# A delta-rule kernel: the product with the triangular inverse as four 32x32 products instead of one block-diagonal 128x128

## Chip, cores, metric

The kernel runs on one core of a Trainium2 chip. The metric is the device time of one launch in microseconds (us), the median of several runs.

## What is computed

Three layers run one after the other; the change sits in the first, a linear attention with the delta rule (4 batches, 8 heads, 768 tokens, head size 48). For each of the 32 batch-head pairs a 48x48 state is carried over the tokens:

```
for t in range(S):
    y[:, :, t] = q_t @ state
    v_old = k_t @ state
    state = state + beta_t * outer(k_t, v_t - v_old)
```

Its output, as 3072 rows of 384, goes through a mixture of 8 experts that picks one expert for each row (w1 to 1024, ReLU, w2 back, times the gate), and then through a dense layer 384 to 2048 to 384 with x * sigmoid(x).

## The kernel before

The tokens are cut into 24 chunks of 32 (C = 32, NC = 24). Within a chunk the recurrence is a unit lower triangular system; the kernel inverts its 32x32 matrix for every head and chunk and multiplies the residual R = v - k @ state by it. Every fp16 operand is held as a high and a low part, and every product is three matmuls (high-high, high-low, low-high; THREE in the code).

The 128 partitions hold four groups of heads (HQ = 4) with 32 tokens each, `rows(hh)` being the 32 partitions of group hh. In the free dimension there are eight units (G = 8), worked in two halves (h = 0, 1) of four units (HU = 4). So one unit is four heads, 32 partitions each.

The inverses of four chunks at a time (IB = 4) are made by GpSimd (`inversion`), scaled and transposed back by VectorE (`turn_out`, lines 1064 and 1068), and cast to two fp16 parts, the high one by ScalarE (`cast_t`, line 744), the low one by VectorE (line 1072). This gives T16, which is compact: for each unit, partition group hh holds the 32x32 inverse of its own head. TensorE's product of line 481 contracts over all 128 partitions, so `expand_t(c)` (line 1082, VectorE) copies the four 32x32 blocks of each unit onto the diagonal of a 128x128 tile, TB16, whose other entries GpSimd zeroed once at the start (line 1391). It is four copies for each chunk, 96 in all.

Each engine has its own instruction order, written out by hand, and semaphores between them. For chunk c the work around the change is:

- TensorE: `state_products` (line 470) for both halves; products that prepare a chunk seven ahead (`gram`, line 455; only up to chunk 16); `updates(c, 0)` (line 481); a gram; `updates(c, 1)`; a gram; `add_to_state` (line 490), transposes for a later chunk (line 444), `outputs` (line 503). `updates(c, 1)` waits for `low_u(c, 0)`, since both halves share a bank of PSUM. In chunks 17 to 23, where there is nothing left to prepare, router steps take the free places (`logit_step`: transposes of line 529, products of line 517); four a chunk in chunks 17 to 20, two in 21 and 22, one in 23. In chunks 17 to 20 one stands before `updates(c, 0)` and one right behind `updates(c, 1)`.
- VectorE: residuals (line 1099) and their low parts (line 1105), `low_u` (line 1112) for the result of each update, and between `low_u(c, 0)` and `low_u(c, 1)` the `expand_t` of the next chunk if that is in the same block of four. At a block boundary, and before chunk 0, `expand_t` stands instead right behind line 1072 and ahead of the next chunk's first residual.
- ScalarE: `cast_r`, a copy out of PSUM (line 708), `cast_u` (line 756) which reads the result of `updates`, and then a long row of other casts and copies (lines 775, 708, 761, 730, 737, 720, 769, 782, 717).

Of the kernel before, what the change touches and what calls it, by code (L numbers as in the profile page):

```python
# [6 lines left out]
F16 = mybir.dt.float16  # L7
I32 = mybir.dt.int32
ALU = mybir.AluOpType
# [3 lines left out]
B, H, S, D = 4, 8, 768, 48  # L13
E, DM, F, FF = 8, 384, 1024, 2048
P = 128
C = 32
N = B * S
HQ = P // C
G = B * H // HQ
GB = H // HQ  # L20
NC = S // C
# [10 lines left out]
HU = G // 2  # L32
IB = P // HQ // G
# [15 lines left out]
rows = lambda hh: slice(hh * C, hh * C + C)  # L49
# [3 lines left out]
ch = lambda c, h: 2 * c + h + 1  # L53
# [56 lines left out]
class Sems:  # L110
    def __init__(self, nc, ctx):
        new = lambda name: ctx.enter_context(nc.semaphore(name))
        ring = lambda name, n: [new(f"{name}{i}") for i in range(n)]
        self.consts, self.iota_mm, self.iota_sb, self.zero_k, self.zeros = map(new, ("consts", "iota_mm", "iota_sb", "zero_k", "zeros"))
        self.k_load, self.q_load, self.sq_load = ring("k_load", NS), ring("q_load", NS), ring("sq_load", IB)
        self.v_load, self.x_store = ring("v_load", 2), ring("x_store", 2)
        self.stage_load, self.parts_store = ring("stage_load", 2), ring("parts_store", 2)
        self.beta_load, self.wg_load = new("beta_load"), new("wg_load")
        self.x_load = ring("x_load", NT)
        self.sq_mul, self.sq_sum, self.root, self.norm_step, self.inv_norm = map(new, ("sq_mul", "sq_sum", "root", "norm_step", "inv_norm"))  # L120
        self.k_norm, self.k_hi, self.k_lo = map(new, ("k_norm", "k_hi", "k_lo"))
        self.k_tr, self.q_tr, self.l_hi, self.gram, self.prep_empty = map(new, ("k_tr", "q_tr", "l_hi", "gram", "prep_empty"))
        self.a_copied, self.p_hi, self.p_lo = map(new, ("a_copied", "p_hi", "p_lo"))
        self.a_turned, self.a_scaled, self.t_step, self.t_scaled, self.t_turned = map(new, ("a_turned", "a_scaled", "t_step", "t_scaled", "t_turned"))
        self.prod_done = new("prod_done")
        self.t_hi, self.t_lo, self.t_wide = map(new, ("t_hi", "t_lo", "t_wide"))
        self.ks, self.r32, self.r_hi, self.r_lo, self.tr = map(new, ("ks", "r32", "r_hi", "r_lo", "tr"))
        self.u_hi, self.u_lo, self.ku, self.s_hi, self.s_lo = map(new, ("u_hi", "u_lo", "ku", "s_hi", "s_lo"))
        self.pu, self.y_out = map(new, ("pu", "y_out"))
        self.w_scaled, self.w_hi, self.w_lo_dve, self.w_lo_pool = map(new, ("w_scaled", "w_hi", "w_lo_dve", "w_lo_pool"))  # L130
        self.x_turned, self.xt_act, self.xt_dve, self.logits = map(new, ("x_turned", "xt_act", "xt_dve", "logits"))
        self.route, self.shifted, self.expd, self.keep_set, self.counts = map(new, ("route", "shifted", "expd", "keep_set", "counts"))
        self.slots, self.pos, self.ids, self.ids_mm, self.token = map(new, ("slots", "pos", "ids", "ids_mm", "token"))
        self.w1_load, self.w2_load = ring("w1_load", NW), ring("w2_load", NW)
        self.xs_load, self.ys_store = ring("xs_load", 3), ring("ys_store", 2)
        self.xs_turned, self.xs_hi, self.xs_lo = map(new, ("xs_turned", "xs_hi", "xs_lo"))
        self.l1, self.l2, self.h_hi, self.h_lo, self.ys_out = map(new, ("l1", "l2", "h_hi", "h_lo", "ys_out"))
        self.f_load, self.f_hi, self.f_lo = map(new, ("f_load", "f_hi", "f_lo"))
        self.xg_load, self.o_store = ring("xg_load", 2), ring("o_store", 2)
        self.xg_gated, self.xg_turned, self.xt_hi, self.xt_lo = map(new, ("xg_gated", "xg_turned", "xt_hi", "xt_lo"))  # L140
        self.up, self.sig, self.silu, self.g_hi, self.g_lo, self.down, self.o_out = map(new, ("up", "sig", "silu", "g_hi", "g_lo", "down", "o_out"))


class Tensors:
    def __init__(self, nc, ctx):
# [12 lines left out]
        with ExitStack() as att:  # L158
            sb = lambda name, shape, dt=F32: att.enter_context(nc.sbuf_tensor(name, shape, dt))
            self.K_in = sb("K_in", [P, NS, G, 2, D])  # L160
            self.Q_in = sb("Q_in", [P, NS, G, 2, D])
            self.A_st = sb("A_st", [P, C, IB * G])
            self.A_inst = sb("A_inst", [P, C, C])
            self.T_inst = sb("T_inst", [P, C, C])
            self.T_st = self.A_inst
            self.K_sq = sb("K_sq", [P, IB * G, D])
            self.wg = sb("wg", [P, KD, E])
            self.x_homes = [x[:].rearrange("p n g s d -> p (n g s d)")[:, i * DM:(i + 1) * DM] for x in (self.Q_in, self.K_in) for i in range(8)]
            self.XT = self.K_sq[:].rearrange("p u d -> p (u d)")
            self.V_in = sb("V_in", [P, 2, G, D])  # L170
            self.norm = sb("norm", [P, 4, IB * G])
            self.inv_norm = sb("inv_norm", [P, 2, IB * G])
            self.K16 = sb("K16", [P, LEAD, 2, G, D2], F16)
            self.L16 = sb("L16", [D2, LEAD, 2, G, 4, 2 * C], F16)
            self.P_sb = sb("P_sb", [P, G, 2, C])
            self.P16 = sb("P16", [P, 1 + LEAD * 2 * (G + 1), 2 * C], F16)
            self.beta_inst = sb("beta_inst", [P, NI, C])
            self.prod = sb("prod", [P, 17 * 16])
            self.T16 = sb("T16", [P, 2, IB * G, C], F16)
            self.TB16 = sb("TB16", [P, 2, 2, G, P], F16)  # L180
            self.S16 = sb("S16", [D2, 2, 2, HU * 2, D], F16)
            self.R_sb = sb("R_sb", [P, 2, HU, D])
            self.R16 = sb("R16", [P, 2, 2, HU, D], F16)
            self.U16 = sb("U16", [P, 2, 2, HU, 2, D], F16)
            self.Y_sb = sb("Y_sb", [P, 2, G, D])
            self.stage = sb("stage", [P, 2, PC])
            self.parts = sb("parts", [P, 2, 2, PC], F16)
# [229 lines left out]
def tensor_program(pe, t, s):  # L417
    w = Waits(pe)
# [54 lines left out]

    def updates(c, h):
        w.wait_ge(s.r_lo, ch(c, h))
        w.wait_ge(s.t_wide, HQ * (c + 1))
        if h:
            w.wait_ge(s.u_lo, 2 * ch(c, 0))
        for a in range(HU):
            for i, (pt, pr) in enumerate(THREE):  # L480
                m = pe.matmul(u_bank[:, (h * HU + a) * D:(h * HU + a + 1) * D], t.TB16[:, c % 2, pt, h * HU + a],  # L481
                              t.R16[:, h, pr, a], start=i == 0, stop=i == 2)
        m.then_inc(s.tr, 1)

    def add_to_state(c, h):
# [203 lines left out]
def scalar_program(act, dram, t, s):  # L689
    w = Waits(act)  # L690
# [48 lines left out]
    def cast_t(n):  # L739
        for u in range(0, IB * G, G):  # L740
            w.wait_ge(s.t_turned, 4 * n + 4)
            if n:
                w.wait_ge(s.t_wide, HQ * IB * n)
            act.copy(t.T16[:, 0, u:u + G], t.T_st[:, :, u:u + G].rearrange("p i u -> p u i")).then_inc(s.t_hi, 1)
            yield

    def cast_r(c, h):
# [229 lines left out]
def vector_program(dve, t, s):  # L977
# [82 lines left out]
    def turn_out(n):  # L1060
# [8 lines left out]
            yield  # L1069
        for q, u in enumerate(range(0, IB * G, G)):  # L1070
            w.wait_ge(s.t_hi, IB * n + q + 1)
            dve.tensor_tensor(t.T16[:, 1, u:u + G], t.T_st[:, :, u:u + G].rearrange("p i u -> p u i"), t.T16[:, 0, u:u + G], ALU.subtract).then_inc(s.t_lo, 1)
            yield

    def expand_t(c):
        at = (c % IB) * G
        w.wait_ge(s.t_lo, IB * (c // IB + 1))
        w.wait_ge(s.zeros, 5)
        if c >= 2:
            w.wait_ge(s.tr, ch(c - 2, 1))  # L1080
        for hh in range(HQ):
            dve.tensor_copy(t.TB16[rows(hh), c % 2, :, :, rows(hh)], t.T16[rows(hh), :, at:at + G]).then_inc(s.t_wide, 1)

    def low_k(c):
        w.wait_ge(s.k_hi, c + 1)
# [80 lines left out]
    empty(TURN["q", LEAD - 1, 1])  # L1166
    low_p(LEAD - 2, 1)
    advance([turn_out(0)])
    expand_t(0)
    step = 0  # L1170
    for c in range(NC):
        ahead, grams = c + LEAD < NC, c + LEAD - 1 < NC
        early = c + 1 < NC and c % IB < IB - 1
        logits = 4 if NC - LEAD < c < NC - 3 else 2 if c == NC - 3 or c == NC - 2 else 1 if c == NC - 1 else 0
        if c + LEAD <= NC:
            convert_low(LEAD + c - 1)
# [19 lines left out]
        if logits == 4:  # L1196
            logit_step(step)
            step += 1
        if early:
            expand_t(c + 1)  # L1200
        low_u(c, 1)
        if grams:
            empty(TURN["g", c + LEAD - 1, 1, 0])
# [27 lines left out]
            empty(TURN["q", c + LEAD, 0])  # L1231
            empty(TURN["q", c + LEAD, 1])
        advance(side)
        if c + 1 < NC and not early:
            expand_t(c + 1)
    while step <= NT:
        logit_step(step)
        step += 1
# [136 lines left out]
def gpsimd_program(pool, dram, t, s):  # L1375
# [9 lines left out]
        pool.affine_select(out=t.causal[rows(hh), :], in_=t.ones[rows(hh), 0:C], compare_op=ALU.is_gt, fill=0.0, base=0,  # L1385
                           pattern=[[1, C]], channel_multiplier=-1).then_inc(s.consts, 1)
    w.wait_ge(s.consts, 6)
    for i, x in enumerate((t.Q_in[:], t.S16[:], t.U16[:], t.P16[:, 0::G + 1], t.TB16[:])):
        if i:
            w.wait_ge(s.zeros, i)  # L1390
        pool.memset(x, 0.0).then_inc(s.zeros, 1)
# [139 lines left out]
```

## Time and profile before

| what | value |
|---|---|
| time, median of 3 runs | 1374.7 us (1370.26 to 1377.68) |
| the profiled execution's own time | 1378.82 us |
| its span, first to last instruction | 1377.1 us |
| instructions in it | 25810 |
| TensorE busy over the span | 1045.6 us, 76% |
| VectorE busy | 674.6 us, 49% |
| ScalarE busy | 583.9 us, 42% |
| GpSimd busy | 368.6 us, 27% |

The chunk loop begins at about 161 us of the span and its last update ends at about 621 us; before it lies the preparation, after it routing, the experts (about 660 to 960 us) and the dense layer. A row names the engine (PE TensorE, PEld its weight loads, DVE VectorE, ACT ScalarE, POOL GpSimd), the line of the kernel, the output and inputs, their shapes and how many instructions are merged in it. Matmuls overlap one another, so the busy time of a group is shorter than the number times the mean.

### The profile page before, as it was taken

Reading aid. Unit: us, or ns where it says so; the run is one execution under the profiler, and the core shown is the slowest. Engines: PE = TensorE matmul, PEld = TensorE weight load, DVE = VectorE, ACT = ScalarE, POOL = GpSimd, SP = SyncE. Lnnn points to the kernel's source line nnn. Section 1 sums busy time; section 2 is a strip of 40 time slices with the busy share of each in tenths; the row PEclk is TensorE's granted clock in tenths of the full one; section 3 lists DMA queues with packets and bytes.
Section 4 is the critical chain, followed back from the end, with each engine's and each line's share of the span. In section 5 each row is a group of like instructions: output and inputs, shape, how many; then the busy total and the mean of one; then the engine's idle time right before and its main releaser. Section 6 shows DMA issues by size and latency. Waiting matters only on the chain.

```text
span 1377.1 us, 25810 instructions
## 1 busy us (share of the span) xinstructions
PE 1045.6 (76%) x10397; PEld 773.6 (56%) x10397; DVE 674.6 (49%) x1285; ACT 583.9 (42%) x1185; POOL 368.6 (27%) x500
## 2 busy tenths in 40 slices
PE   2355367576675756774798998995989999999998
PEld 2345356475565646773677776784435454546455
DVE  4566687887878774665223222222551515151500
ACT  1566557576585764452123222221541414151410
POOL 5018568474685628000110110102110101000000
PEclk9556667566666765565799999997999999999999
DMA  5664345444444335454476785632000101000000
GB/s 94 156 178 121 110 101 143 131 96 119 109 118 120 96 112 174 139 156 139 167 277 247 286 323 210 234 153 64 23 23 18 30 18 29 18 6 18 6 18 29
DMA packets 187432, 158.70 MB, mean 115 GB/s; under 512 B 137313, under 2 KB 169953, under 8 KB 182833
## 3 DMA queue, kind: packets, MB, share of 16 engines
q1 hardware_dynamic: 176784, 133.85, 32.1%
q0 software_dynamic: 3520, 10.82, 2.8%
q10 hardware_dynamic: 7008, 12.39, 2.5%
q8 instruction: 82, 1.34, 0.4%
q14 instruction: 38, 0.30, 0.1%
HBM read 163.49 MB, written 40.70 MB: 148 GB/s over the span
## 4 chain that ended last, share of the span: by engine, by line
PE 46%; ACT 19%; DVE 18%; DMA 5%; issue 5%; SPq 3%; POOL 3%; ACTq 0%; DVEq 0%; POOLq 0%
PE bank L672 14%; PE bank L659 12%; PE bank L629 8%; PE bank L619 6%; ACT A_st L708 3%; DMA f_stage<-in_moe_w_out 3%; ACT stage L775 2%; DVE parts L1127 2%; DVE R_sb L1099 2%; ACT parts L782 2%; ACT Y_sb L769 2%; DVE L L1008 1%; PE bank L517 1%; DVE U L1112 1%; ACT L L720 1%
## 5 line engine op out<-in xcount | busy, mean ns | idle before, releaser
L659 PE MATMUL bank<-xT,WI 128*128 128x512 f16 x864 | 197.3, 393 | 8.6 <-DVE xT L1351 8.6
L672 PE MATMUL bank<-WO,gT 128*128 128x384 f16 x1152 | 188.0, 326 | 0.0
L455 PE MATMUL bank<-L 96*128 96x128 f16 x1152 | 127.7, 301 | 40.1 <-DVE L L1008 20.2
L672 PEld LDWEIGHTS bank<-WO,gT 128*128 128x128 f16 x1152 | 112.7, 98 | 75.0
L659 PEld LDWEIGHTS bank<-xT,WI 128*128 128x128 f16 x864 | 86.4, 101 | 118.1 <-issue 15.2
L629 PE MATMUL bank<-W,hT 128*128 128x384 f16 x744 | 130.9, 334 | 15.6 <-DVE hT L1334 15.3
L455 PEld LDWEIGHTS bank<-L 96*128 96x128 f16 x1152 | 113.2, 141 | 45.1 <-DVE L L1008 24.0
L1412 POOL TENSOR_TENSOR prod<-A_inst,T_inst 128x31 f32<-128x31 f32 (+15 forms) x186 | 106.3, 571 | 102.9 <-DVE A_inst L1056 89.8
L619 PE MATMUL bank<-xsT,W 128*128 128x128 f16 x2232 | 130.9, 220 | 0.5 <-DVE xsT L1324 0.5
L619 PEld LDWEIGHTS bank<-xsT,W 128*128 128x128 f16 x2232 | 128.3, 98 | 1.5 <-DVE xsT L1324 0.9
L1415 POOL TENSOR_TENSOR T_inst<-T_inst,prod 128x31 f32<-128x31 f32 (+15 forms) x186 | 118.5, 637 | 14.6
L629 PEld LDWEIGHTS bank<-W,hT 128*128 128x128 f16 x744 | 72.9, 100 | 64.2 <-DVE hT L1334 16.5
L481 PE MATMUL bank<-R,TB 128*128 128x48 f16 x576 | 30.6, 212 | 100.3 <-DVE R L1105 64.6
L1362 DVE TENSOR_TENSOR gT<-g,gT 128x512 f16<-128x512 f32 x96 | 66.5, 692 | 65.7 <-ACT gT L955 65.7
L1461 POOL DMA_INDIRECT xs_in<-x_rows,token_i x31 | 29.5, 951 | 243.7 <-PE bank L600 217.8
L955 ACT CAST gT<-g 128x512 f16<-128x512 f32 x96 | 59.3, 618 | 81.2 <-DVE g L1360 81.2
L481 PEld LDWEIGHTS bank<-R,TB 128*128 128x128 f16 x576 | 25.9, 115 | 109.3 <-DVE R L1105 74.5
L963 ACT ACTIVATE o_sb<-bank 128x384 f32<-128x384 f32 x24 | 11.8, 491 | 165.5 <-PE bank L672 165.5
L1476 POOL DMA_INDIRECT xg<-y_sorted,pos_i x24 | 22.8, 952 | 215.6 <-PE bank L646 166.3
L708 ACT COPY A_st<-bank 32x128 f32<-32x128 f32 x192 | 70.6, 368 | 13.6 <-PE bank L455 10.2
L1360 DVE TENSOR_TENSOR g<-bank,sig 128x512 f32<-128x512 f32 x96 | 65.7, 684 | 21.3 <-ACT sig L951 21.3
L444 PE MATMUL bank<-ident,K_in 128*96 128x128 f32 x192 | 40.4, 351 | 44.1 <-DVE P_sb L1001 31.5
(147 smaller groups left out, 1648.8 us busy)
## 6 DMA issues: line engine op xcount, KB each, us to landing
W<-w_parts SPq DMA_DIRECT2D x62, 1536.0 KB
stage<-in_moe_w SPq DMA_DIRECT2D x32, 768.0 KB, 5.5
w_parts<-parts SPq DMA_DIRECT2D x64, 384.0 KB, 3.0
y_sorted<-ys ACTq DMA_DIRECT2D x31, 192.0 KB, 3.4
K_sq<-in_k SPq DMA_DIRECT2D x96, 48.0 KB, 2.3
K_in<-in_k SPq DMA_DIRECT2D x96, 48.0 KB, 2.0
Q_in<-in_q SPq DMA_DIRECT2D x96, 48.0 KB, 2.1
V_in<-in_v SPq DMA_DIRECT2D x96, 48.0 KB, 2.1
```

Of the source, the lines that this page charges most:

```text
L455: m = pe.matmul(b[:, a * P:(a + 1) * P], l16[:, pk, g0 + a, odd * P:(odd + 1) * P], l16[:, pq, g0 + a, odd * P:(odd + 1) * P], start=i == ...
L481: m = pe.matmul(u_bank[:, (h * HU + a) * D:(h * HU + a + 1) * D], t.TB16[:, c % 2, pt, h * HU + a], t.R16[:, h, pr, a], start=i == 0, stop ...
L619: m = pe.matmul(b[:, f_ * P:(f_ + 1) * P], t.w1h(j, pw)[:, kd, fi * P:(fi + 1) * P], t.xsT[:, j % 2, px, kd * P:(kd + 1) * P], start=(kd = ...
L629: m = pe.matmul(b[:, 0:DM], t.hT[:, j % 2, ph, fi * P:(fi + 1) * P], t.w2h(j, pw)[:, fi, :], start=(fi == 0 and i == 0), stop=(fi == KF - ...
L659: m = pe.matmul(b[:], wi[:, pw, kd, fi * P:(fi + 1) * P], t.xT[:, n % 2, px, kd], start=(kd == 0 and x == 0), stop=(kd == KD - 1 and x == 2))
L672: m = pe.matmul(b[:, 0:DM], t.gT[:, n % 2, pg, fi, a * P:(a + 1) * P], wo[:, pw, fi, :], start=(fi == 0 and x == 0), stop=(fi == KFF - 1 a ...
L708: act.copy(t.A_st[rows(hh), :, at:at + HU].rearrange("p j u -> p u j"), view[rows(hh), :, hh]).then_inc(s.a_copied, 1)
L955: act.copy(t.gT[:, n % 2, 0, fi], t.g32[:, i % 2]).then_inc(s.g_hi, 1)
L1360: dve.tensor_tensor(t.g32[:, i % 2], bank[2 + i % 3][:], t.sig[:, i % 2], ALU.mult).then_inc(s.silu, 1)
L1362: dve.tensor_tensor(t.gT[:, n % 2, 1, fi], t.g32[:, i % 2], t.gT[:, n % 2, 0, fi], ALU.subtract).then_inc(s.g_lo, 1)
L1412: pool.tensor_tensor(pr, t.A_inst[:, j, j + 1:].unsqueeze(2).to_broadcast([P, r, m]), t.T_inst[:, j, 0:m].unsqueeze(1).to_broadcast([P, r, ...
L1415: pool.tensor_tensor(t.T_inst[:, j + 1:, 0:m], t.T_inst[:, j + 1:, 0:m], pr, ALU.add).then_inc(s.t_step, 1)
```

## The change

`updates` no longer reads TB16. For each of the three part pairs it issues four matmuls, one for each partition group: a 32x32 stationary tile, taken from T16 at the group's partitions, times the 32 rows of R at the same partitions, into the same 32 partitions of the result. `expand_t`, TB16, its zeroing and the semaphore t_wide are gone. T16 gets a second buffer, since the products now read it during the whole block, and `cast_t` waits for the last update of the block before the previous one where it waited for the expansions of the previous one.

```diff
-            self.T16 = sb("T16", [P, 2, IB * G, C], F16)
-            self.TB16 = sb("TB16", [P, 2, 2, G, P], F16)
+            self.T16 = sb("T16", [P, 2, 2, IB * G, C], F16)
...
     def updates(c, h):
         w.wait_ge(s.r_lo, ch(c, h))
-        w.wait_ge(s.t_wide, HQ * (c + 1))
+        w.wait_ge(s.t_lo, IB * (c // IB + 1))
         if h:
             w.wait_ge(s.u_lo, 2 * ch(c, 0))
         for a in range(HU):
             for i, (pt, pr) in enumerate(THREE):
-                m = pe.matmul(u_bank[:, (h * HU + a) * D:(h * HU + a + 1) * D], t.TB16[:, c % 2, pt, h * HU + a],
-                              t.R16[:, h, pr, a], start=i == 0, stop=i == 2)
+                for hh in range(HQ):
+                    m = pe.matmul(u_bank[rows(hh), (h * HU + a) * D:(h * HU + a + 1) * D], t.T16[rows(hh), c // IB % 2, pt, c % IB * G + h * HU + a],
+                                  t.R16[rows(hh), h, pr, a], start=i == 0, stop=i == 2)
         m.then_inc(s.tr, 1)
...
     def cast_t(n):
         for u in range(0, IB * G, G):
             w.wait_ge(s.t_turned, 4 * n + 4)
-            if n:
-                w.wait_ge(s.t_wide, HQ * IB * n)
-            act.copy(t.T16[:, 0, u:u + G], t.T_st[:, :, u:u + G].rearrange("p i u -> p u i")).then_inc(s.t_hi, 1)
+            if n >= 2:
+                w.wait_ge(s.tr, ch(IB * (n - 1) - 1, 1))
+            act.copy(t.T16[:, n % 2, 0, u:u + G], t.T_st[:, :, u:u + G].rearrange("p i u -> p u i")).then_inc(s.t_hi, 1)
             yield
...
-            dve.tensor_tensor(t.T16[:, 1, u:u + G], t.T_st[:, :, u:u + G].rearrange("p i u -> p u i"), t.T16[:, 0, u:u + G], ALU.subtract).then_inc(s.t_lo, 1)
+            dve.tensor_tensor(t.T16[:, n % 2, 1, u:u + G], t.T_st[:, :, u:u + G].rearrange("p i u -> p u i"), t.T16[:, n % 2, 0, u:u + G], ALU.subtract).then_inc(s.t_lo, 1)
             yield
-
-    def expand_t(c):
-        at = (c % IB) * G
-        w.wait_ge(s.t_lo, IB * (c // IB + 1))
-        w.wait_ge(s.zeros, 5)
-        if c >= 2:
-            w.wait_ge(s.tr, ch(c - 2, 1))
-        for hh in range(HQ):
-            dve.tensor_copy(t.TB16[rows(hh), c % 2, :, :, rows(hh)], t.T16[rows(hh), :, at:at + G]).then_inc(s.t_wide, 1)
...
-    expand_t(0)
...
-        if early:
-            expand_t(c + 1)
...
-        if c + 1 < NC and not early:
-            expand_t(c + 1)
...
-    for i, x in enumerate((t.Q_in[:], t.S16[:], t.U16[:], t.P16[:, 0::G + 1], t.TB16[:])):
+    for i, x in enumerate((t.Q_in[:], t.S16[:], t.U16[:], t.P16[:, 0::G + 1])):
```

## Rows read from the trace of the kernel before

**Rows 1.** Busy time by stretch: chunks 0 to 16, chunks 17 to 23.

```profile
core 0: us, PE busy (x) PEld busy (x) DVE busy (x) ACT busy (x) POOL busy (x), PEclk, DMA share, GB/s
163.00:515.00 352.00, 228.52 (x3496) 211.23 (x3496) 280.34 (x596) 237.59 (x541) 207.50 (x290) 0.66 0.42 111
515.00:624.00 109.00, 79.55 (x1097) 76.19 (x1098) 61.89 (x141) 55.11 (x119) 33.14 (x58) 0.56 0.52 153
```

**Rows 2.** Waits in 163 to 515 us: total, times, longest.

```profile
ACT U L756 <- PE bank L481: 16.4, 17, 1.2
```

**Rows 3.** Timeline of chunk 4 (start, duration, engine; idle before in brackets).

```profile
248.44 0.66 PE L481 MATMUL bank<-R,TB 128*128 128x48 f16 x12 [6.09 <-DVE R L1105]
...
250.22 0.67 ACT L756 ACTIVATE U<-bank 64x192 f16<-64x192 f32 x2
...
252.01 0.64 PE L481 MATMUL bank<-R,TB 128*128 128x48 f16 x12 [1.63 <-DVE U L1112]
252.24 1.23 DVE L1082 COPY TB<-T 32x512 f16<-32x512 f16 x4
...
252.69 0.67 ACT L756 ACTIVATE U<-bank 64x192 f16<-64x192 f32 x2 [1.15 <-PE bank L481]
```

**Rows 4.** The chain that ended last, chunk 4 to chunk 5.

```profile
252.01 0.65 PE bank L481 x12
...
269.75 0.37 DVE R_sb L1099
```

**Rows 5.** Timeline of chunks 17 to 19.

```profile
532.05 1.20 PE L490 MATMUL bank<-U,K 128*96 128x96 f16 x12 [1.09 <-DVE U L1112]
...
548.70 1.20 PE L490 MATMUL bank<-U,K 128*96 128x96 f16 x12 [0.34 <-DVE U L1112]
...
557.50 0.69 PE L481 MATMUL bank<-R,TB 128*128 128x48 f16 x12
...
558.22 0.67 ACT L756 ACTIVATE U<-bank 64x192 f16<-64x192 f32 x2
...
559.47 0.64 PE L481 MATMUL bank<-R,TB 128*128 128x48 f16 x12 [1.28 <-DVE U L1112]
...
559.93 1.43 PE L517 MATMUL bank<-wg,K_sq 128*128 128x8 f32 x6
```

**Rows 6.** Timeline, first update of chunk 20 and of chunk 23.

```profile
577.92 0.66 PE L481 MATMUL bank<-R,TB 128*128 128x48 f16 x12 [3.86 <-DVE R L1105]
...
579.29 0.67 ACT L756 ACTIVATE U<-bank 64x192 f16<-64x192 f32 x2
...
618.31 0.66 PE L481 MATMUL bank<-R,TB 128*128 128x48 f16 x12 [0.66 <-DVE R L1105]
...
619.32 0.66 ACT L756 ACTIVATE U<-bank 64x192 f16<-64x192 f32 x2
```

**Rows 7.** Timeline of VectorE at the boundary between chunks 3 and 4.

```profile
245.60 1.24 DVE L1082 COPY TB<-T 32x512 f16<-32x512 f16 x4
246.87 0.73 DVE L1099 SCALAR_TENSOR_TENSOR R_sb<-V_in,bank 64x192 f32<-64x192 f32 x2
```

**Rows 8.** Timeline of GpSimd, its first work behind the zeroing of TB16.

```profile
14.88 1.47 POOL L1398 TENSOR_TENSOR K_in<-K_in,inv_norm 128x768 f32<-128x768 f32 x1 [1.64 <-DVE inv_norm L1043]
```

**Rows 9.** Line 481's durations, then timeline rows at the low and the high clock.

```profile
L481 PE MATMUL bank<-R,TB x576: 182/215/248, 163.0 to 621.1; 128*128 128x48 f16 x192
...
252.01 0.24 PE L481 MATMUL bank<-R,TB 128*128 128x48 f16 x2 [1.63 <-DVE U L1112]
...
200.27 2.12 PE L470 MATMUL bank<-S,L 96*128 96x48 f16 x48
...
176.43 1.38 PE L470 MATMUL bank<-S,L 96*128 96x48 f16 x48
```

**Rows 10.** Busy time in chunk 18, and router products where the clock was high.

```profile
539.50:556.00 16.50, 14.87 (x181) 14.23 (x181) 9.30 (x21) 8.40 (x18) 11.38 (x23) 0.50 0.40 115
...
567.61 0.81 PE L517 MATMUL bank<-wg,K_sq 128*128 128x8 f32 x6
```

More of the change, by code:

```diff
@@ L125, in __init__ @@
         self.prod_done = new("prod_done")
-        self.t_hi, self.t_lo, self.t_wide = map(new, ("t_hi", "t_lo", "t_wide"))
+        self.t_hi, self.t_lo = map(new, ("t_hi", "t_lo"))
         self.ks, self.r32, self.r_hi, self.r_lo, self.tr = map(new, ("ks", "r32", "r_hi", "r_lo", "tr"))
@@ L1172, in vector_program @@
         ahead, grams = c + LEAD < NC, c + LEAD - 1 < NC
-        early = c + 1 < NC and c % IB < IB - 1
         logits = 4 if NC - LEAD < c < NC - 3 else 2 if c == NC - 3 or c == NC - 2 else 1 if c == NC - 1 else 0
```

## The prediction

> **What bounds the kernel now.** I read first the busy time by stretch. In chunks 0 to 16 (163 to 515 us) no engine is full: VectorE is busy 280 of 352 us, ScalarE 238, TensorE 229; in chunks 17 to 23 TensorE leads with 80 of 109 us, at a granted clock of 0.56 [rows 1]. Neither stretch is set by one engine's throughput, so I went to the chain that ended last and to the waits. In a chunk with preparation work the chain runs from VectorE to the second update on TensorE, from there to ScalarE, along ScalarE's row of casts, and over VectorE to the next chunk's residuals [rows 4]. The waits say the same from ScalarE's side: it waits for line 481 in each of the 17 chunks, 16.4 us in all, 1.15 us in chunk 4 [rows 2, 3]. So the second update of a chunk lies on the path, and whatever it gains or loses reaches the next chunk. The first does not: in chunk 4 it ends at 248.44 + 0.66 = 249.10, and ScalarE, busy with other copies, takes its result at 250.22, 1.12 us later [rows 3].
>
> In chunks 17 to 19 that cover is gone. The first update ends at 557.50 + 0.69 = 558.19 and ScalarE takes it at 558.22; the second is followed on TensorE by a router step, without a pause [rows 5]. Both updates are on the path. In chunks 20 to 23 ScalarE takes the first one 0.71 us after its end in chunk 20 and 0.35 us after in chunk 23 [rows 6], about 0.5 us on average, 2.0 us over the four.
>
> **What goes.** The 96 copies of `expand_t`. Most lie beside the path: in chunk 4 the four copies at 252.24 take 1.23 us while ScalarE reads the second update, and ScalarE goes on without them [rows 3]. What that cover is worth is seen where it fails: in chunks 17 and 18 `low_u(c, 1)`, which stands right behind the copies, comes late, and TensorE waits for it 1.09 and 0.34 us ahead of line 490 [rows 5]. At the block boundaries the copies stand in front of the next chunk's first residual, which starts 0.03 us after them: 245.60 to 246.87, so 1.27 us [rows 7]. There are five such boundaries and the start of chunk 0, all with this order in the code: 6 x 1.27 = 7.6 us. Gains: 7.6 + 1.1 + 0.3 = 9.0 us. The zeroing of TB16 costs nothing now: behind it GpSimd waits another 1.64 us for VectorE's norms [rows 8]; that wait grows. The new wait of `cast_t` asks for an update at least four chunks back, and its second buffer moves no other work; I cost both at nothing, since `cast_t` and ScalarE's queue behind it wait for VectorE's transposes anyway.
>
> **What comes.** Each update is 48 products in place of 12, each with its own weight load: 36 x 48 = 1728 more of either over the loop. A product still streams 48 columns. What one more costs is its spacing to the one before. Two prices are in the trace, both for products of 48 columns with a weight load each. With one duration taken off the burst (0.18 us at the high clock, 0.215 at the low, [rows 9]), 48 products in 1.38 us are (1.38 - 0.18) / 47 = 25 ns apart, and 48 in 2.12 us are (2.12 - 0.215) / 47 = 40 ns apart. The second is 48 columns at 1.2 GHz. The first is more than 48 columns at 2.4 GHz, which would be 20 ns; something else holds it, and it holds at the low clock too: in the first products of an update at 252.01, two products take 0.24 us, so the second starts 0.24 - 0.215 = 0.025 us after the first, and only then does the stream of 40 ns set in [rows 9]. So I read 25 ns as the pace at which load and product are handed out.
>
> The 32x32 tiles sit on four different row groups and four different column groups. If these work side by side, the stream no longer binds and the pace does: 48 x 25 = 1.20 us against 12 x 40 = 0.48 now, 0.72 us more (0.90 at the high clock). If they don't, each streams its 48 columns alone: 48 x 40 = 1.92, 1.44 us more. Bounds further out: nothing, if four tiles go out in the slot of one; and 48 x 0.215 - 0.48 = 9.8 us, if no two tiles overlap at all, against which every row of overlapping products speaks. I take 0.72 us: the first two products of 252.01 are the row that is nearest, as there the stream does not bind yet.
>
> Sum over the chunks: the second update of chunks 0 to 16, 17 x 0.72 = 12.2 us; the first is hidden, as 0.72 is under 1.12. Both in 17 to 19: 6 x 0.72 = 4.3. Both in 20 to 23: 8 x 0.72 - 2.0 = 3.8. Together 20.3 us.
>
> Then the change between whole-array and tiled products. The trace has no tiled product; from below it costs nothing, from above one product's full duration, 0.21 us, as if the array had to run empty. In chunks 0 to 16 TensorE is idle before the second update (1.63 us, [rows 3]), and what it does next is not ScalarE's next need. It shows in the updates of 17 to 23 with TensorE work right before or behind: about 12 places, 0 to 2.5 us; I take the middle, 1.3. The Trainium skill, "TensorEngine Tiling (Array Packing)", section "Tiling Modes", states that changing the tiling mode drains the engine; by it the upper end would hold, 1.2 us more than I take, and no run here shows it yet.
>
> Net: 20.3 + 1.3 - 9.0 = 12.6 us. On the profiled execution (1378.8 us) that is 1391.4; it lies 4.1 us above the median of the runs shown, so I put the change on the median: 1374.7 + 12.6 = 1387 us. 31 of the 48 updates count in the sum, so each 10 ns of spacing is worth 31 x 0.48 = 15 us. Own range of this case 1381 to 1398: the scatter of the runs (4 us), the switches (2.5 us), and a pace up to 30 ns.
>
> **Rivals.** *The tiles stream one after the other* (40 ns). For it: every burst at the low clock is bound by its stream today [rows 9]. Against it: the tiles share no row or column group. Then 17 x 1.44 + 6 x 1.44 + 8 x 1.44 - 2.0 = 42.6, and 42.6 + 1.3 - 9.0 = 34.9 us; the first updates of chunks 0 to 16 stand out of their cover by up to 1.44 - 1.12 = 0.32, at most 5.4 us more. 1410 to 1415 us.
>
> *Four tiles in the slot of one* (the other side). Then the updates cost what they do now and the gains stay: 1.3 - 9.0 = -7.7, 1367 us, faster. For it: disjoint tiles. Against it: 25 ns between two products is the least that the bursts of rows 9 show. It decides below 16 ns: with 0.29 us more per burst, 27 x 0.29 = 7.8 us eat the gain (the first updates of chunks 20 to 23 being covered). The Trainium skill, "TensorE: Matmul & The Clock Gate", Part 3, has tiles start about 4 ns apart; by it a burst grows by 36 x 4 = 144 ns, an estimate, and the time would be 1374.7 + 27 x 0.144 - 7.7 = 1371 us. The bursts here show 25 ns, though of products in one and the same tile.
>
> *TensorE's clock rises* where it leads. In chunk 18 the granted clock is 0.50 throughout, with TensorE busy 14.87 of 16.5 us; a router step's products take 1.43 us there and 0.81 at the high clock [rows 5, 10]. If longer bursts brought the high clock to chunks 17 to 19, each would lose 14.87 x (1 - 0.81 / 1.43) = 6.4 us; two of them pay for the whole loss, three give 12.6 - 19.3 + 1.1 = -5.6, 1369 us. Against it: an engine that is busy nine tenths of the time already stays at 0.50.
>
> *Loads or drains between tiles are exposed*, spacing above 40 ns: at 70 ns, 48 x 70 - 480 = 2.9 us a burst, over 80 us slower.
>
> **Chances.** Forecast 0.60; stream alone 0.20; four in one slot 0.09; clock 0.05; exposed loads 0.06. The range 1377 to 1414 holds the forecast's case and nearly all of the second, and little of the others: 0.8. A measurement of this kernel can tell about 0.5% (7 us) from no change. Faster by more: half of the four-in-one case and a little of the clock's, 0.06. Within: the rest of these and the low end of the forecast, 0.14. Slower: 0.80.
>
> **What the profile after would show.** The updates as 48 products of 32x32 with a burst of 1.2 + 0.2 us in place of 0.64; ScalarE's wait ahead of line 756 at 1.9 us instead of 1.15; no copies between line 1072 and the residuals, so boundaries 1.27 us shorter; ScalarE's rows in between unchanged; the experts and the dense layer unchanged. It is wrong if the burst is far from 1.4 us, if the wait of ScalarE does not grow by what the burst grows, or if the granted clock in 515 to 624 us leaves 0.56.

## The result and the profile after

The kernel after takes 1365.34 us (median of 6 runs, 1360.91 to 1366.05), the one before, run beside it, 1376.55 (1370.26 to 1381.67). The ratio is 0.991 with a 95% interval of 0.9892 to 0.9928: 9.9 to 14.9 us faster, where I forecast 12.6 us slower. The profiled execution took 1365.99 us, its span is 1364.3 against 1377.1.

The group of line 481 in the list on the profile's page (busy us, mean ns of one, then idle before), and the line's shortest, median and longest duration in ns; they answer to [rows 9]:

```profile
L481 PE MATMUL bank<-R,T 32*32 32x48 f16 x2304 | 31.4, 208 | 95.6 <-DVE R L1096 59.3
```

```profile
L481 PE MATMUL bank<-R,T x2304: 177/210/219, 160.7 to 611.5; 32*32 32x48 f16 x192
```

Four times as many products, each as long as one was (median 210 ns, before 215), and the engine is busy 31.4 us with them. They overlap far more than those of before did. The timeline of chunk 4, for [rows 3] and [rows 7]:

```profile
241.28 2.17 DVE L1072 TENSOR_TENSOR T<-A_inst,T 128x256 f16<-128x256 f32 x4 [0.70 <-ACT T L744]
243.36 0.73 DVE L1090 SCALAR_TENSOR_TENSOR R_sb<-V_in,bank 64x192 f32<-64x192 f32 x2
...
244.93 0.67 PE L481 MATMUL bank<-R,T 32*32 32x48 f16 x48 [4.67 <-DVE R L1096]
...
246.70 0.67 ACT L756 ACTIVATE U<-bank 64x192 f16<-64x192 f32 x2
...
248.49 0.67 PE L481 MATMUL bank<-R,T 32*32 32x48 f16 x48 [1.51 <-DVE U L1103]
...
249.21 0.67 ACT L756 ACTIVATE U<-bank 64x192 f16<-64x192 f32 x2 [1.19 <-PE bank L481]
```

Two things are to be seen. The residual (line 1090) follows the low part of the inverse (line 1072) without a gap: the 1.27 us of copies are gone from the boundary. And a burst of 48 products takes 0.67 us, where one of 12 took 0.64 to 0.66. With one duration off, (0.67 - 0.21) / 47 = 10 ns from one product to the next, on the mean: four tiles start within the 40 ns that one product of the whole array held for itself. The same burst, cut off at 248.58, at 248.60 and at 248.62 us, has 9, 13 and 13 products:

```profile
248.49 0.27 PE L481 MATMUL bank<-R,T 32*32 32x48 f16 x9 [1.51 <-DVE U L1103]
248.49 0.31 PE L481 MATMUL bank<-R,T 32*32 32x48 f16 x13 [1.51 <-DVE U L1103]
248.49 0.31 PE L481 MATMUL bank<-R,T 32*32 32x48 f16 x13 [1.51 <-DVE U L1103]
```

Four start within 20 ns and none in the next 20. In the trace's starts the four of this round lie 5, 2 and 8 ns apart, and the next round begins 25 ns later, 40 ns behind the one before. The second update is still on the path, as the chain shows (for [rows 4]), but ScalarE's wait for it over the 17 chunks grew from 16.4 us [rows 2] to 17.8, by 0.08 us a chunk and not by 0.75:

```profile
248.49 0.69 PE bank L481 x48
249.21 0.32 ACT U L756
```

```profile
ACT U L756 <- PE bank L481: 17.8, 17, 1.6
```

Busy time in chunks 0 to 16 and 17 to 23, for [rows 1]:

```profile
core 0: us, PE busy (x) PEld busy (x) DVE busy (x) ACT busy (x) POOL busy (x), PEclk, DMA share, GB/s
160.70:508.60 347.90, 229.54 (x4720) 211.57 (x4720) 250.65 (x529) 237.31 (x541) 207.02 (x291) 0.67 0.43 114
508.60:614.00 105.40, 82.49 (x1593) 78.86 (x1594) 52.77 (x117) 54.47 (x118) 32.76 (x57) 0.53 0.54 158
```

In chunks 0 to 16 TensorE issues a third more products in the same busy time (229 us), and VectorE is busy 30 us less. In the second stretch the granted clock is 0.53, lower than before.

**Where the time went.** I cut the spans at three points: the first residual of chunk 0, that of chunk 17, and the first product of the experts (line 619); all starts are read from the traces. The kernel before was profiled a second time (run e10 below).

| stretch, us | before | again | after |
|---|---|---|---|
| start to chunk 0 | 161.4 | 160.8 | 159.1 |
| chunks 0 to 16 | 354.0 | 354.8 | 349.4 |
| chunk 17 to the experts | 151.8 | 151.8 | 148.9 |
| together, to the experts | 667.2 | 667.4 | 657.5 |
| experts to the end | 709.9 | 709.7 | 706.7 |

About 9.8 us come from the part that the change touches and 3 from the experts and the dense layer, which it does not touch. In the first part, the boundaries can be read one by one: chunks 3, 7, 11 and 15, from one chunk's first residual to the next, were 24.74, 24.74, 23.91 and 22.56 us long and are 23.46, 23.36, 22.66 and 21.40.

### The profile page after: what moved, and what is told of

Same layout as the page of the kernel before. It is cut to its first block, busy times and chain, and to the rows that moved or that the text cites. A ratio compares the mean times of both kernels' runs of the same rounds, so it can differ in the third digit from the quotient of the medians.

```text
span 1364.3 us, 29140 instructions
## 1 busy us (share of the span) xinstructions
PE 1047.6 (77%) x12125; PEld 774.2 (57%) x12125; DVE 633.2 (46%) x1189; ACT 583.5 (43%) x1185; POOL 363.9 (27%) x499
## 4 chain that ended last, share of the span: by engine, by line
PE 48%; ACT 19%; DVE 17%; DMA 5%; issue 4%; SPq 3%; POOL 3%; ACTq 0%; DVEq 0%; POOLq 0%
PE bank L672 14%; PE bank L659 12%; PE bank L629 8%; PE bank L619 7%; ACT A_st L708 3%; ACT stage L775 2%; ACT parts L782 2%; DVE parts L1118 2%; DVE R_sb L1090 2%; DMA f_stage<-in_moe_w_out 2%; ACT Y_sb L769 2%; PE bank L517 2%; DVE L L1008 1%; PE bank L481 1%; ACT L L720 1%
## 5 line engine op out<-in xcount | busy, mean ns | idle before, releaser
L454 PE MATMUL bank<-L 96*128 96x128 f16 x1152 | 122.0, 292 | 44.3 <-DVE L L1008 23.2
L659 PEld LDWEIGHTS bank<-xT,WI 128*128 128x128 f16 x864 | 86.4, 101 | 117.4 <-issue 13.8
L629 PE MATMUL bank<-W,hT 128*128 128x384 f16 x744 | 131.4, 335 | 12.5 <-DVE hT L1319 12.5
L454 PEld LDWEIGHTS bank<-L 96*128 96x128 f16 x1152 | 106.8, 136 | 51.8 <-DVE L L1008 27.8
L481 PE MATMUL bank<-R,T 32*32 32x48 f16 x2304 | 31.4, 208 | 95.6 <-DVE R L1096 59.3
L481 PEld LDWEIGHTS bank<-R,T 32*32 32x32 f16 x2304 | 25.8, 109 | 105.9 <-DVE R L1096 69.8
```

What stands on the lines that cost most here:

```text
L454: m = pe.matmul(b[:, a * P:(a + 1) * P], l16[:, pk, g0 + a, odd * P:(odd + 1) * P], l16[:, pq, g0 + a, odd * P:(odd + 1) * P], start=i == ...
L481: m = pe.matmul(u_bank[rows(hh), (h * HU + a) * D:(h * HU + a + 1) * D], t.T16[rows(hh), c // IB % 2, pt, c % IB * G + h * HU + a], t.R16[ ...
L629: m = pe.matmul(b[:, 0:DM], t.hT[:, j % 2, ph, fi * P:(fi + 1) * P], t.w2h(j, pw)[:, fi, :], start=(fi == 0 and i == 0), stop=(fi == KF - ...
L659: m = pe.matmul(b[:], wi[:, pw, kd, fi * P:(fi + 1) * P], t.xT[:, n % 2, px, kd], start=(kd == 0 and x == 0), stop=(kd == KD - 1 and x == 2))
```

## The experiments

Each ratio is to the kernel before, run on the same chip beside it. Edits are against the kernel after, or, where it is said, against the one before.

**e1: the products alone.** The copies stay, in their places, into a tile that nothing reads.

```diff
...
+    def expand_t(c):
+        at = (c % IB) * G
...
+        for hh in range(HQ):
+            dve.tensor_copy(t.TB16[rows(hh), :, :, rows(hh)], t.T16[rows(hh), c // IB % 2, :, at:at + G]).then_inc(s.t_wide, 1)
...
+    expand_t(0)
...
+        if early:
+            expand_t(c + 1)
...
+        if c + 1 < NC and not early:
+            expand_t(c + 1)
...
```

> Tiled products as in the changed kernel, and the 96 copies of expand_t put back at their old places, into a tile that nobody reads. Theory 1 (all of the gain is the copies that stood on the path; four disjoint tiles run in the slot of one product): bursts of 0.67 us, and the time is that of the kernel before plus the switches between whole-array and tiled products, about 12 x 0.13 = 1.6 us: ratio 1.000 to 1.003. Theory 2 (the tiled products themselves, or the clock, bring the gain): the time stays near that of the changed kernel, ratio 0.991 to 0.994.

Measured: 1376.08 us against 1375.91, ratio 0.9997 (0.9979 to 1.0015).

**e2: the copies alone.** Before, with whole-array products, but only the copies for chunks 0 and 1; from chunk 2 on the products use inverses of earlier chunks.

```diff
-        w.wait_ge(s.t_wide, HQ * (c + 1))
+        w.wait_ge(s.t_lo, IB * (c // IB + 1))
+        w.wait_ge(s.t_wide, HQ * min(c + 1, 2))
...
-        if early:
+        if c == 0:
             expand_t(c + 1)
...
-        if c + 1 < NC and not early:
-            expand_t(c + 1)
```

> The kernel before with its whole-array products, but expand_t only for chunks 0 and 1; all later chunks multiply by the inverses of those two (so the values differ). Left out are the copies at the five boundaries (5 x 1.27 = 6.4 us) and the early ones, of which those ahead of chunks 18 and 19 stood on the path (1.1 + 0.3). Theory 1: 7.8 us faster than before or somewhat more, ratio 0.992 to 0.995. Theory 2: no change, 0.998 to 1.001.

Measured: 1363.3, ratio 0.9901 (0.9871 to 0.993). So the copies alone give a gain of this size; the products changed alone are worth nothing that can be told (e1), with bursts of 0.67 us as in the kernel after. A row of e1:

```profile
251.58 0.67 PE L482 MATMUL bank<-R,T 32*32 32x48 f16 x48 [1.52 <-DVE U L1113]
```

The table at the end of this section shows that the nothing of e1 has two parts that cancel.

**e3: the order of the products.** In each unit the three products of one tile stand behind one another, where the four tiles took turns.

```diff
-            for i, (pt, pr) in enumerate(THREE):
-                for hh in range(HQ):
+            for hh in range(HQ):
+                for i, (pt, pr) in enumerate(THREE):
```

> The changed kernel with the two inner loops of updates exchanged: the three products of one head group follow one another on the same 32x32 tile, then the next group. Theory 1 (a tile takes its next product only after 40 ns at the low clock, other tiles at once): a unit takes 4 x (2 x 40 + 5) = 340 ns, a burst 1.36 + 0.2 = 1.5 us, 0.85 us more; by the path as I counted it (31 of 48 bursts less 2.0 us) 24 us more than the changed kernel, about 1390 us, ratio to before 1.010. Theory 2 (small products are handed out 10 ns apart, whatever the tile): burst 0.67 us and the time of the changed kernel, ratio 0.991.

Measured: 1365.95, ratio 0.9918 (0.9887 to 0.9948). In chunk 4:

```profile
245.31 0.71 PE L481 MATMUL bank<-R,T 32*32 32x48 f16 x48 [4.77 <-DVE R L1096]
248.88 0.69 PE L481 MATMUL bank<-R,T 32*32 32x48 f16 x48 [1.48 <-DVE U L1103]
```

The burst grows by 0.02 to 0.04 us. Had each product waited for the one ahead of it in the program, two in three would have kept 40 ns and the burst would be near 1.5 us. So a product that waits for its own tile does not hold up those of other tiles behind it in the program. This is concluded from the length of the burst; the trace does not say which start belongs to which tile.

**e4: which tiles.** All products take weights and residuals from partitions 0 to 31; the four output groups stay. The result is then made of the first heads' inverses and residuals alone.

```diff
-                    m = pe.matmul(u_bank[rows(hh), ...], t.T16[rows(hh), c // IB % 2, pt, c % IB * G + h * HU + a],
-                                  t.R16[rows(hh), h, pr, a], start=i == 0, stop=i == 2)
+                    m = pe.matmul(u_bank[rows(hh), ...], t.T16[rows(0), c // IB % 2, pt, c % IB * G + h * HU + a],
+                                  t.R16[rows(0), h, pr, a], start=i == 0, stop=i == 2)
```

> The changed kernel with all four products of a group read from the first 32 partitions (row group 0), each into its own column group; the values of three groups are thereby wrong. If disjoint row groups are what lets four products share a slot: 40 ns each, bursts of 48 x 40 + 0.2 = 2.1 us, and the time over 1400 us. If different column groups are enough: bursts of 0.67 us.

Measured, in one run: 1363.57 us, and in chunk 4

```profile
244.86 0.66 PE L481 MATMUL bank<-R,T 32*32 32x48 f16 x48 [5.38 <-DVE R L1096]
```

Four column groups are enough; the rows may be shared. The Trainium skill, "TensorE: Matmul & The Clock Gate", Part 3, section "The mechanism", has weight loads overlap running products only where the row group differs. The 0.66 us here, with 48 loads into one row group, do not bear that out.

**e6: one tile's own pace.** The tile of group 0 gets each of its products four times, 84 products in a burst, 48 of them on that one tile.

```diff
-            for i, (pt, pr) in enumerate(THREE):
-                for hh in range(HQ):
+            for i, (pt, pr), hh in [(i, p, 0) for _ in range(4) for i, p in enumerate(THREE)] + [(i, p, hh) for i, p in enumerate(THREE) for hh in (1, 2, 3)]:
+                if True:
```

> The changed kernel with the accumulation of head group 0 done four times over (each overwrites the last), the other three once: 84 products a burst, 48 of them on one 32x32 tile. Theory by tile (a tile takes a product every 40 ns at the low clock, tiles work side by side): 48 x 40 + 0.2 = 2.1 us a burst, 1.44 us more; as in the case of streams one after the other, 43 to 48 us over the changed kernel, about 1410 us, ratio 1.024 to 1.028. Theory by hand-out (small products leave about 9 ns apart, whatever the tile): 84 x 9 + 0.2 = 0.95 us, about 0.3 us more, 7 us over the changed kernel, ratio 0.996.

Measured: 1412.24, ratio 1.0246 (1.0213 to 1.028).

```profile
251.30 2.10 PE L481 MATMUL bank<-R,T 32*32 32x48 f16 x84 [4.67 <-DVE R L1096]
```

The burst follows the 48 of the one tile, (2.10 - 0.21) / 47 = 40 ns apart, and the other 36 hide beside them. So a tile has the slot that the whole array had, and the four run theirs at once. The 33.9 us lost against before are near what the prediction had for its rival with serial streams (34.9), which is the same lengthening of the burst. In the profile, 33.3 us of the loss lie ahead of the experts. Against the kernel after, chunks 0 to 16 grow by 29.1 us, where the prediction's count of bursts gives 17 x 1.44 + 5.4 = 29.9, and chunk 17 to the experts by 13.8, where it gives 6 x 1.44 + 8 x 1.44 - 2.0 = 18.2.

**e5: twice the products on every tile.** Each group of three is issued twice over, the second starting the sum afresh.

```diff
-            for i, (pt, pr) in enumerate(THREE):
+            for i, (pt, pr) in enumerate(2 * THREE):
...
-                                  t.R16[rows(hh), h, pr, a], start=i == 0, stop=i == 2)
+                                  t.R16[rows(hh), h, pr, a], start=i % 3 == 0, stop=i % 3 == 2)
```

> The changed kernel with every accumulation of updates done twice (the second overwrites the first), 96 products a burst in place of 48, spread evenly over the four tiles. It tests the count of bursts on the path with a known price. If a tile takes a product every 40 ns, a burst grows by 12 x 40 = 480 ns to 1.15 us; with 31 of 48 bursts on the path less 2.0 us of cover that is 12.9 us over the changed kernel, about 1378 us, ratio to before about 1.001. If all 48 bursts counted it would be 23 us, ratio 1.009; if only the second ones 11.5.

Measured: 1394.27, ratio 1.0121 (1.0086 to 1.0156), some 16 us above what I expected. Most bursts take 1.15 us as they should. Eight of the 48 take 1.44 to 3.6, and TensorE then waits for nothing that the trace shows:

```profile
187.89 1.02 PE L481 MATMUL bank<-R,T 32*32 32x48 f16 x84 [1.05 <-DVE U L1103]
191.18 0.31 PE L481 MATMUL bank<-R,T 32*32 32x48 f16 x12 [2.27 <-issue]
```

The burst stops after 84 products and goes on 2.27 us later. TensorE stops like this in other lines too: in the chunk loop 8.8 us in all ahead of line 481, 1.9 ahead of line 454, 3.7, in one stop, ahead of line 490, and 0.6 elsewhere; the kernel after has none over 0.2 us. That is 15.0 us, and in this profile the experts start 25.0 us later than in the kernel after, where 12.9 were expected. So the run is no clean test of the count of bursts, which it was made for.

The queue that fetches instructions moved 82 packets before, 95 after and 113 here. A packet of 16384 bytes was under way during this stop (from 188.97 us, for 0.92) and during the two others of over 2 us; in the shorter ones there was none, or only its end. That it is the supply of instructions that ran out is argued from this; no run varied it alone. In the kernel after the bursts all lie between 0.53 and 0.67 us, so it cost nothing there.

**e7: the zeroing of the tile.** After, with GpSimd zeroing 2 x 128x2048 values that nothing reads, in the place of the old zeroing.

```diff
+            self.TB16 = sb("TB16", [P, 2, G, P], F16)
...
-    for i, x in enumerate((t.Q_in[:], t.S16[:], t.U16[:], t.P16[:, 0::G + 1])):
+    for i, x in enumerate((t.Q_in[:], t.S16[:], t.U16[:], t.P16[:, 0::G + 1], t.TB16[:], t.TB16[:])):
```

> The changed kernel with GpSimd's zeroing of TB16 put back (3.5 us, in two pieces over a tile half as large, as both buffers don't fit). If that zeroing holds VectorE up while it runs, the instruction of line 1026 takes about 1.3 us again in place of 0.18 and the chunk loop starts about 1 us later than in the changed kernel (160.1 us after the start of the profile in place of 159.0). If the 1 us was scatter: 0.18 and 159.0.

Measured, in one run: 1364.23 us; chunk 0 begins at 159.05, in the kernel after at 159.14. It costs nothing, but not for want of an effect. Rows of e7, then of after:

```profile
9.73 3.67 POOL L1377 MEMSET TB<- 128x2048 f16 x2
...
12.02 1.42 DVE L1027 TENSOR_SCALAR norm<-norm 128x32 f32<-128x32 f32 x1 [0.30 <-ACT norm L725]
```

```profile
11.96 0.18 DVE L1026 TENSOR_SCALAR norm<-norm 128x32 f32<-128x32 f32 x1 [0.29 <-ACT norm L724]
```

While GpSimd zeroes, a small instruction of VectorE takes 1.42 us in place of 0.18, and it ends just as the zeroing does (13.40 and 13.44). The norms come 1.3 us later, and the 145 us of preparation that follow take that up.

**e8 and e11: the two kinds of copies.** Against before: of the expansions (four copies each) e8 leaves out all but one of those ahead of `low_u(c, 1)`, 17 of them, e11 the five at block boundaries; the products then use older inverses.

```diff
...
-        if early:
+        if c == 0:
             expand_t(c + 1)
```

> The kernel before with whole-array products, without 17 of the 18 copies that stand between low_u(c, 0) and low_u(c, 1); chunks not at the head of a block then multiply by the inverse of an earlier chunk (values differ). The copies at the boundaries stay. As I counted: 1.1 + 0.3 = 1.4 us faster, ratio 0.999. If the early copies also hold other engines up in every chunk, 3 us or more, ratio 0.998 or less.

```diff
...
-        if c + 1 < NC and not early:
-            expand_t(c + 1)
```

> The kernel before without the copies at the five block boundaries (chunks 4, 8, 12, 16, 20 multiply by the inverse of two chunks earlier, so values differ); those ahead of chunk 0 and the 18 early ones stay. By my count 5 x 1.27 = 6.4 us faster, ratio 0.9954. If the copies at the boundaries were covered by another wait: 1.000.

Measured: e8 1371.15, ratio 0.9941 (0.9921 to 0.996); e11 1368.44, ratio 0.9915 (0.9891 to 0.994). By its ratio e8 falls where the expectation put early copies that hold other engines up in every chunk. Its profile does not bear that out: chunks 0 to 16 take 354.8 us, as they do before (354.0 and 354.8). **e10: before once more**, with no edit.

> The kernel before, unchanged, run as a candidate: ratio 1.000, and a second profile of it. If the 3 us by which its first profile is longer in the experts stage (299.0 us from the first product of the experts to the first of the dense layer, against 296.6 in the changed kernel) belong to the kernel, they are there again; if they are scatter, this profile lies between 294 and 299 like the others.

Measured: 1377.2 against 1377.39, ratio 0.9991 (0.9973 to 1.0009). By the stretch that the expectation names this does not decide: 297.8 us, between 299.0 and 296.6. To the end of the span it is there again: 709.7 from the first product of the experts, 709.9 in the first profile, 706.7 in the kernel after.

**e9: a further step.** With the copies gone, an update needs only its own chunk's part of the inverse. After, with the cast and the low part of one chunk at the boundary and those of the other three inside the next chunk.

```diff
-        w.wait_ge(s.t_lo, IB * (c // IB + 1))
+        w.wait_ge(s.t_lo, c + 1)
...
-        for q, u in enumerate(range(0, IB * G, G)):
+        yield from low_t(n, 0, 1)
...
+        if c % IB == 0:
+            side.append(low_t(c // IB, 1, IB))
```

> The changed kernel, but updates of a chunk waits only for the eight units of T16 that it reads: at a block boundary one cast (line 744) and one low part (line 1072) are made ahead of the next chunk, the other three of each inside it, in gaps where ScalarE and VectorE wait today. The boundary loses three low parts, 3 x 0.54 = 1.6 us, six times (chunk 0 too): 9.8 us under the changed kernel if the gaps hold them, ratio to before about 0.984. Rival: the three casts push the casts of the residual or of the first update back by what the boundary gains: no faster than the changed kernel, ratio 0.991.

Measured: 1362.45, ratio 0.9898 (0.9873 to 0.9922): not to be told from the kernel after, though in its profile the experts start at 654.9 us in place of 657.5, 2.1 of it by an earlier chunk 0. VectorE at the boundary of chunks 3 and 4, and at the end of chunk 4:

```profile
241.28 0.59 DVE L1080 TENSOR_TENSOR T<-A_inst,T 128x256 f16<-128x256 f32 x1 [0.69 <-ACT T L744]
241.79 0.73 DVE L1098 SCALAR_TENSOR_TENSOR R_sb<-V_in,bank 64x192 f32<-64x192 f32 x2
...
263.07 3.35 DVE L1126 TENSOR_TENSOR parts<-stage,parts 128x768 f16<-128x768 f32 x2
266.35 0.73 DVE L1098 SCALAR_TENSOR_TENSOR R_sb<-V_in,bank 64x192 f32<-64x192 f32 x2
```

The residual starts 1.57 us sooner at the boundary (243.36 - 241.79), but chunk 4 is now 24.56 us long (266.35 - 241.79) in place of 22.51. Its end is set by VectorE's row of work there, and the three parts that were moved have joined that row or pushed other work into it.

**The stretches of all that.** Difference to the second profile of before, in us, read as in the table above, each from one profiled execution:

| stretch | e1 products | e8 early copies | e11 boundary copies | e2 both copies | after |
|---|---|---|---|---|---|
| to the experts | +2.1 | -1.4 | -8.7 | -9.2 | -9.9 |
| experts to the end | -3.1 | -3.3 | 0.0 | -3.5 | -3.0 |

Up to the experts the parts add up: e8 and e11 give -10.1, e2 -9.2. What breaks the sum is the second row, which has two values. It also hides what the products cost in e1, which is level only since its 2.1 us are given back in the experts. The rest of the difference that e8's runs show (8 us by its ratio) is not in its profiled execution, which took 1374.16 us and so 3 more than their median.

What goes with the second row can be seen. ScalarE's waits for its loads of dense-layer weights during the experts (total, times, longest), before and after:

```profile
ACT WO L903 <- DMA f_stage<-in_moe_w_out: 6.4, 2, 4.2
```

```profile
ACT WO L903 <- DMA f_stage<-in_moe_w_out: 4.7, 1, 4.7
```

Such a load is late twice in before, in e10 and in e11, and once in the other ten profiles. ScalarE's cast of it stands in one row with the casts of the hidden layer that TensorE needs: TensorE's wait ahead of line 629 is 15.3 us in before and 12.5 after. What makes it one or two is open. It is not the time at which the experts start, as e1 starts them at 669.5 us, later than before, and has one; not the copies alone, as e1 has them all; not the products alone, as e2 and e8 have the old ones. The three profiles with two late loads are those with both the old products and the early copies, which none of the other ten has, so the two together are not ruled out. Nor is chance: the runs of before alone lie up to 11 us apart (1370.26 to 1381.67).

## Why the prediction was wrong

The step that failed is "So I read 25 ns as the pace at which load and product are handed out", and with it "I take 0.72 us". The rows it rested on were of products that share one tile, the whole array; they tell how soon that tile takes its next product, and nothing of another tile. Measured are 10 ns between products of four tiles, and 40 between those of one (e6). A burst grew by at most 0.03 us at the low clock (0.64 to 0.67; first updates had 0.66 to 0.69 before) and by 0.07 at the high (0.46 to 0.53). Of the 20.3 us in the sum, about 31 x 0.03 = 0.9 came, an estimate.

What happened is the rival of four tiles in the slot of one, with 1367 us; its sum had no term for the bursts. I gave it 0.09, because 25 ns was the least that the rows showed; that was evidence about one tile only, as the prediction itself said when it set 25 ns beside a rule with 4. That rule, the Trainium skill's "TensorE: Matmul & The Clock Gate", Part 3, with some 4 ns between the starts of tiles, gave 1371. The trace agrees with the rule: in the round of four read above the starts lie 5, 2 and 8 ns apart, 5 on the mean. The estimate failed in how I used it: it added 4 ns to the burst of before for each of 36 more products, but the starts of a round fall into the 40 ns of one slot, which the burst of before had spent already.

**The copies at the boundaries:** 1.27 us each, predicted. The four measured chunks lost 1.28, 1.38, 1.25 and 1.16, and chunk 0 starts 1.7 to 2.3 us sooner, of which 1.26 was the expansion ahead of it. e11 gives 8.7 for five, where five times 1.27 are 6.4: its boundaries are 1.35 to 2.0 us shorter than those of e10. Why some lose more than the copies lasted was not followed up.

**The early copies:** 1.4 predicted, 1.4 in e8 up to the experts, and that is luck. Nothing in chunks 0 to 16 is right. But chunk 17 is 1.43 us shorter, not 1.09, and chunk 18 is 1.47 shorter, not 0.34, with a granted clock of 0.59 in place of 0.50; and chunks 20 and 21 are 2.1 us longer, also by the clock (below).

**A load in chunk 17** is in none of the prediction's terms. Ahead of `updates(17, 0)` TensorE waits for a load of Q_in that its first router step needs. Before and after:

```profile
522.79 0.87 PE L529 MATMUL bank<-ident,Q_in 128*128 128x128 f32 x3 [9.20 <-DMA Q_in<-x_rows]
```

```profile
514.23 0.87 PE L529 MATMUL bank<-ident,Q_in 128*128 128x128 f32 x3 [7.45 <-DMA Q_in<-x_rows]
```

The wait is 9.0 to 9.3 us in all five profiles with the old products and 7.1 to 8.0 in all eight with the tiled ones. So about 1.7 us of what the kernel after gains ahead of the experts come neither from a copy nor from a shorter burst. SyncE issues the load sooner there (3.0 us behind the chunk's first residual, 4.8 before); why is open.

**Which bursts count:** 31 of 48 fits e6 in chunks 0 to 16 (29.1 us, 29.9 counted) and gives too much from chunk 17 on (13.8, 18.2 counted). **The switches:** 1.3 taken. e1's 2.1 us hold them, but also 0.9 for the bursts, 2.4 of the clock (below) and a chunk 17 that is 1.4 shorter, with the earlier load, so they can't be had from it. On single places the line after a tiled burst starts 0.13 us later than after an untiled one: line 517 follows 0.46 us behind the burst's start in [rows 5] and 0.59 here:

```profile
533.41 0.67 PE L481 MATMUL bank<-R,T 32*32 32x48 f16 x48 [1.36 <-DVE U L1103]
534.00 1.45 PE L517 MATMUL bank<-wg,K_sq 128*128 128x8 f32 x6
```

By their modelled ends, line 517 starts 0.08 us ahead of the end of the burst, and 0.18 before; so the change costs some 0.1 us at such a place and not the 0.21 of a whole product; at 12 places that would be 1.2 to 1.6, an estimate. The Trainium skill ("TensorEngine Tiling (Array Packing)", section "Key Properties") states that such a change drains the engine; with modelled ends the trace does not show whether the array ran empty.

**The zeroing:** nothing, right; but it reached VectorE, which the prediction did not see. **The second buffer and the new wait:** nothing, right: line 744 waits for VectorE's transposes alone, 17.9 us in all (19.3 before), and never for line 481. **The clock:** taken as unchanged, with a rise as a rival; it rose in chunk 18 and fell in chunks 20 and 21. Windows of chunks 18, 20 and 21, before and then after:

```profile
538.15:554.80 16.65, 15.02 (x186) 14.38 (x183) 9.45 (x21) 8.40 (x18) 12.63 (x24) 0.50 0.40 114
576.21:590.76 14.55, 10.59 (x155) 10.18 (x155) 8.44 (x21) 8.19 (x18) 0.00 (x0) 0.60 0.22 63
590.76:603.16 12.40, 9.34 (x168) 9.13 (x164) 7.90 (x20) 7.81 (x17) 0.00 (x0) 0.72 0.63 176
```

```profile
528.54:544.11 15.57, 13.69 (x265) 13.07 (x262) 7.55 (x17) 8.40 (x18) 13.77 (x24) 0.60 0.44 120
563.95:579.68 15.73, 12.08 (x221) 11.83 (x222) 7.63 (x17) 8.18 (x18) 0.00 (x0) 0.50 0.35 92
579.68:593.28 13.60, 11.20 (x240) 10.83 (x238) 6.94 (x15) 7.81 (x17) 0.00 (x0) 0.50 0.57 161
```

Chunk 18 is 1.1 us shorter, with a granted clock of 0.60 in place of 0.50, and with the wait of 0.34 us gone. Where TensorE ran a part of chunks 20 and 21 at 2.4 GHz, it now runs them at 1.2 throughout, and each is 1.2 us longer: 2.4 us of the gain given back. e8, with the old products, shows the same 0.50, so the tiles are not needed for it; e4 has 14.69 and 12.53 us there, so it does not always happen. What decides it is open.

**The experts and the dense layer:** taken as unchanged; together they are 3 us shorter in the kernel after. That is a quarter of the difference in the profiles, and its cause is open.

Without the failed term the sum is 1.3 - 9.0 = -7.7, which has the right sign; measured up to the experts are 9.8 in the profile, and the 3 us behind them stand beside it. That the 9.8 lies so near is in part luck, as the load in chunk 17 and the clock are in it and were not in the sum.

## What to carry to other kernels

The spacing of products in one tile says nothing about products in others: price a burst by the slots of its busiest tile, not by its count, and let spacings read from a single tile bound only that tile. Where a block-diagonal operand is built so that one wide product may do, its diagonal blocks as separate small tiles cost next to nothing here (four tiles, 48 columns, bursts of 48), and the copies that stood on the path are saved; bursts of twice the length ran into stops (e5). Work that is moved to a later place in the same engine's row is paid there if that row sets the end (e9).

## What the runs showed of the hardware

- 48 loads and 48 products of 32x32 tiles go out 10 ns apart on the mean at the low granted clock and about 7 at the high ((0.53 - 0.18) / 47), with one row group or four (e4); with a tile's three products behind one another the burst is 0.69 to 0.71 us in place of 0.67 (e3). One tile takes a product every 40 ns at the low clock (e6).
- A burst of 96 such pairs can stop for 0.2 to 2.3 us while TensorE waits for nothing recorded (e5).
- A GpSimd memset stretches a VectorE tensor_scalar of 0.18 us to 1.35 and 1.42 (before, e7). The Trainium skill, "SBUF — State Buffer", section "Who interferes with whom", states that a tensor_scalar can need a pair of ports shared with GpSimd, which whoever issues first holds for its whole instruction; the two ends in e7, 13.40 and 13.44, agree.
- In 13 profiles, a staged load that comes late once instead of twice goes with an end 3 us sooner, in a part of the program that no edit touched; without the cut at the experts, e1 would have read as level in every part.
